# Attention in nine chunks: queries cast early, GpSimd's weight parts last, reciprocals taken before their transpose, and P*V's two parts later in TensorE's order

## The chip, the cores and the metric

The kernel runs on one core of one Trainium2 chip. The metric is the device time of one execution in microseconds. A core has five engines that run side by side and wait for each other through semaphores: TensorE (PE in the profile; its weight loads are PEld), VectorE (DVE), ScalarE (ACT), GpSimd (POOL) and SyncE (SP, which here issues all DMAs in one queue).

## The reference, cut to what matters

Three blocks follow each other: block-causal attention, a gated feed-forward layer with a token shift, and a mixer over tokens and channels. The change is in the attention.

```
scores = (q @ k.T) / sqrt(64)                 # 4 x 8 heads, 576 rows, head size 64
scores = where(row // 64 >= col // 64, scores, -1e9)
scores = scores - max(scores)
attn = exp(scores)
attn = attn / (sum(attn) + 1e-9)
attn_out = attn @ v
```

## The kernel before, in words

Two heads make a pair, and 16 pairs (0 to 15) go through the attention one after the other. A pair's 576 query rows are cut into nine chunks j = 0 to 8 of 64 rows of either head, 128 rows together. Chunk j sees 64(j+1) keys, so nothing that is masked is computed.

To keep precision at the matmul's reduced type, each operand is split into a high part (a cast, `QH`, `KH`) and a low part (the difference, `QL`, `KL`), and a product is three matmuls: high by high, high by low, low by high. The queries' high parts are cast by VectorE (`queries_hi`), all 1152 columns of a pair at once; the low parts are subtracted by GpSimd (`queries_lo`, the helper `low`, L931). `keys` makes the keys' scaled high and low parts on GpSimd (L940, L942, L931). GpSimd also subtracts an eighth of the feed-forward weights in each loop round (`weights_lo`), after VectorE has cast them (`weights_hi`, L622, at the end of VectorE's odd steps).

For a chunk, TensorE makes the scores (`scores`, L351), VectorE their negated maximum (`maximum`, L567), ScalarE the exponential and the row sum (`exponentials`, L812). TensorE then transposes the probabilities in groups g = 0 to 7 (`turn`, L368), ScalarE copies the transposes to SBUF (`keep_turned`, L835), and TensorE multiplies them by V in two parts: `weigh_front` (L390, chunks 0 to 5) and `weigh_back` (L404, chunks 6 to 8). VectorE multiplies the results by the inverse sums and stores them (`keep_front`, `keep_back`).

The inverse sums take a way of their own. The nine row sums of a pair stand in nine columns of `SUM`. TensorE transposes them to nine rows of 128 (`turn_sums`, L378); VectorE adds 1e-9 and takes the reciprocal there (`inverse_sums`, L577 and L579); SyncE writes the rows to DRAM and fetches them again, spread over 64 partitions for each head (`inverses`), into `SPREAD`.

The order on each engine is written out by hand, by `step(it, s, ...)` on TensorE, VectorE and ScalarE. The step of pair p (p = 2 it + s) turns and weighs pair p while it makes scores, maxima and exponentials of pair p+1 and, on VectorE, casts the queries of pair p+2; `weigh_back`, `keep_front` and `keep_back` in it are those of pair p-1. On TensorE, group g is followed by the scores that `FOLLOWING` names: 0 and 1, 2 and 3, 4, 5, 6, 7, none, 8. Scores of chunk 0 wait for the pair's `QL` and `KL`; each later chunk waits for the exponential that frees its PSUM bank. In SyncE's one queue the loads of queries and keys (after the `QL` that frees their buffers), V, the inverses and the weights follow each other in a fixed order.

Of the kernel before, what the change touches and what calls it, by code (L numbers as in the profile page):

```python
# [26 lines left out]
P = 128  # L27
# [33 lines left out]
def program(nc, qT, kT, v, mu_k, mu_r, w_kr, w_v, w_t1, w_t2, w_c1, w_c2, const, out):  # L61
    with ExitStack() as ctx:
# [3 lines left out]
        def at(name, offset, shape, dt=F32):  # L66
            return nc.alloc_sbuf_tensor_at(name, [P] + shape, dt, offset=base + offset)

        def sem(name):
            return ctx.enter_context(nc.semaphore(name))  # L70
# [67 lines left out]
        IDR = at("IDR", o + 512, [P], F32R)  # L138
        SUMG = at("SUMG", o + 1024, [P])
        RINV = at("RINV", o + 1536, [P])  # L140
        MU = at("MU", o + 2048, [2, CD])
# [18 lines left out]
        s_ready, max_done, exp_done = sem("s_ready"), sem("max_done"), sem("exp_done")  # L160
        sums_turned, guard_done, rinv_done = sem("sums_turned"), sem("guard_done"), sem("rinv_done")
        inverse_out = sem("inverse_out")
# [66 lines left out]
        def _(sp):  # L229
# [6 lines left out]
            def next_keys_queries(it, s):  # L236

                pair = it * 2 + s
                sp.wait_ge(q_lo, pair - 1)
                keys_queries(it, s)  # L240
# [6 lines left out]

            def inverses(it, s):

                pair = it * 2 + s
                sp.wait_ge(rinv_done, pair + 1)
                sp.wait_ge(x_back_done, pair - 1 + XB_FREE)
                sp.dma_start(inverse[s].rearrange("h (j q) -> j h q", q=BLOCK),
                             RINV[0:NB, :].rearrange("p (h q) -> p h q", h=2)).then_inc(inverse_out, 16)
                sp.wait_ge(inverse_out, pair * 16 + 16)
                for h in range(2):
                    sp.dma_start(SPREAD[s][DH * h:DH * h + DH, :],
                                 inverse[s, h:h + 1, :].to_broadcast([DH, S])).then_inc(spread_in[s], 16)
# [17 lines left out]
            with sp.Fori(1, PAIRS // 2 - 1) as it:  # L277
                next_keys_queries(it, 1)
                values(it - 1, 1)
                inverses(it - 1, 0)  # L280
                next_keys_queries(it + 1, 0)
                values(it, 0)
                inverses(it - 1, 1)
                weights(it)
            next_keys_queries(PAIRS // 2 - 1, 1)
            values(PAIRS // 2 - 2, 1)
            inverses(PAIRS // 2 - 2, 0)
            values(PAIRS // 2 - 1, 0)
            inverses(PAIRS // 2 - 2, 1)
            weights(PAIRS // 2 - 1)  # L290
            values(PAIRS // 2 - 1, 1)
            for s in range(2):
                inverses(PAIRS // 2 - 1, s)

# [31 lines left out]
        def _(pe):  # L326
# [44 lines left out]

            def turn_sums(it, s):

                pair = it * 2 + s
                pe.wait_ge(exp_done, pair * 9 + 9 + E_FREE)
                pe.wait_ge(x_back_done, pair - 1 + XB_FREE)
                nc.tensor.matmul(PS[0:NB, 7, 2 * P:3 * P], SUM[:, s, 0:NB], IDF[:, :], start=True, stop=True).then_inc(sums_turned, 1)  # L378

# [29 lines left out]
            def step(it, s, before, more):  # L409

                for g in range(8):
                    turn(it, s, g)
                    for j in FOLLOWING[g] if more else ():
                        scores(*ahead(it, s, 1), j)
                    if g == 1:
                        turn_sums(it, s)
                    if g == 2 and before:
                        pe.wait_ge(guard_done, it * 2 + s + 1)
                        weigh_back(*before)
                    if g == 4:  # L420
                        weigh_front(it, s)
# [130 lines left out]
        def _(dve):  # L552
            def alone(dst, src):

                return nc.vector.tensor_reduce(dst, src.unsqueeze(len(src.shape)), AX_X, ALU.max)

            def queries_hi(it, s):

                dve.wait_ge(q_in[s], it * 16 + 16)  # L560
                if later(it):
                    dve.wait_ge(s_ready, (it * 2 + s) * 9 - 9)
                alone(QH[:, s, :, :, :], QR[:, s, :, :, :]).then_inc(q_hi, 1)

# [6 lines left out]
            def inverse_sums(it, s):  # L571

                n = it * 2 + s + 1
                dve.wait_ge(sums_turned, n)
                if later(it) or s:
                    dve.wait_ge(inverse_out, n * 16 - 16)
                nc.vector.tensor_scalar(SUMG[0:NB, :], PS[0:NB, 7, 2 * P:3 * P], 1e-9, None, ALU.add).then_inc(guard_done, 1)  # L577
                dve.wait_ge(guard_done, n)
                nc.vector.reciprocal(RINV[0:NB, :], SUMG[0:NB, :]).then_inc(rinv_done, 1)  # L579

# [43 lines left out]
            def step(it, s, before, more, casts):  # L624
                nxt, then = ahead(it, s, 1), ahead(it, s, 2)
                for j in range(NB):
                    if more:
                        maximum(*nxt, j)
                    if j == 3:
                        inverse_sums(it, s)  # L630
                    if j == 4 and before:
                        keep_front(*before)
                    if j == 5 and before:
                        keep_back(*before)
                    if casts and j == 6:
                        queries_hi(*then)
                if s:
                    weights_hi(it)
# [6 lines left out]
            for z in zeros:  # L645
# [5 lines left out]
                                           op0=ALU.mult, op1=ALU.subtract).then_inc(first_key_lo, 1)  # L651
            dve.wait_ge(q_hi, 1)
            nc.vector.tensor_tensor(QL[:, 0, :, :, :], QR[:, 0, :, :, :], QH[:, 0, :, :, :].bitcast(F32),
                                    ALU.subtract).then_inc(q_lo, 1)
            dve.wait_ge(const_in, 16)
            nc.vector.tensor_copy(IDR[:, :], IDF[:, :]).then_inc(const_ready, 1)
            for j in range(NB):
                maximum(0, 0, j)
                if j == 2:
                    queries_hi(0, 1)  # L660
            dve.sem_inc(x_front_done, XF_FREE)
# [141 lines left out]
        def _(act):  # L803
# [61 lines left out]
            act.wait_ge(q_in[0], 16)  # L865
            nc.scalar.copy(QH[:, 0, :, :, :], QR[:, 0, :, :, :]).then_inc(q_hi, 1)
            for j in range(NB):
# [61 lines left out]
        def _(pool):  # L929
# [16 lines left out]
            def queries_lo(it, s):  # L946
                pool.wait_ge(q_hi, it * 2 + s + 1)
                low(QL[:, s, :, :, :], QR[:, s, :, :, :], QH[:, s, :, :, :], q_lo)
# [12 lines left out]
            with pool.Fori(0, PAIRS // 2 - 1) as it:  # L961
                keys(it + 1, 0)
                queries_lo(it + 1, 0)
                keys(it + 1, 1)
                weights_lo(it)
                queries_lo(it + 1, 1)
            weights_lo(PAIRS // 2 - 1)
# [82 lines left out]
```

## Time and profile before

| | |
|---|---|
| median of 3 runs | 900.17 us (899.0 to 900.75) |
| profiled execution | 898.89 us |
| its span, first to last instruction | 897.1 us |
| mean granted TensorE clock | 0.964 |
| TensorE busy | 820.3 us (91%) |
| VectorE busy | 368.3 us (41%) |
| ScalarE busy | 266.6 us (30%) |
| GpSimd busy | 265.3 us (30%) |
| attention, up to its last step | the first 252 us |
| feed-forward stages | from 272 us to the end |

Busy shares are means over stages of different kinds. In the feed-forward stages TensorE works almost without a gap. In the attention it does not: there the order of the steps and the waits between engines set the time, and the granted clock of TensorE falls at times below 1.

### The profile page before, as it was taken

To read this page: it belongs to the slowest core of one execution; us is meant where nothing else is said; L and a number is where in the kernel's file an instruction comes from. 1 tells how busy PE (TensorE), PEld (TensorE's weight loads), DVE (VectorE), ACT (ScalarE), POOL (GpSimd) and SP (SyncE) were. 2 spreads that over 40 slices of the span, in tenths; PEclk is the share of its full clock that TensorE was granted. 3 is DMA by queue.
4 is the path that set the end of the run, shared out by engine and by line. 5 is a ranking of instruction groups with operands and counts; after the bars stand their busy time and mean duration, and the time that the engine had idled before them with its cause. 6 is when DMAs were issued, how large, how long until landed. Compare 5 with 4: busy or idle time off the path is not lost.

```text
span 897.1 us, 14088 instructions
## 1 busy us (share of the span) xinstructions
PE 820.3 (91%) x4848; PEld 748.8 (83%) x4848; DVE 368.3 (41%) x641; ACT 266.6 (30%) x661; POOL 265.3 (30%) x199
## 2 busy tenths in 40 slices
PE   6696696687669999999999999999999999999998
PEld 5575575566549898988989898899999999999998
DVE  6464464464466554454545726223131212222120
ACT  5554464464343322323232142121020201011010
POOL 4544536536235433343434578000000000000000
PEclk9888898798799999999999999999999999999999
DMA  6333333432112000000000330000000000000000
GB/s 221 106 120 108 126 102 98 132 122 66 56 41 80 1 0 0 0 0 0 0 0 0 140 141 1 0 0 1 36 0 0 35 0 35 0 35 0 35 0 35
DMA packets 25811, 41.99 MB, mean 47 GB/s; under 512 B 3649, under 2 KB 14657, under 8 KB 25793
## 3 DMA queue, kind: packets, MB, share of 16 engines
q1 hardware_dynamic: 25792, 41.77, 13.9%
q8 instruction: 9, 0.15, 0.1%
q14 instruction: 10, 0.07, 0.0%
HBM read 36.97 MB, written 4.79 MB: 47 GB/s over the span
## 4 chain that ended last, share of the span: by engine, by line
PE 78%; POOL 8%; issue 8%; DVE 4%; ACT 1%; DMA 0%; POOLq 0%; DVEq 0%; SPq 0%; ACTq 0%
PE PS L333 66%; PE PS L351 5%; POOL QL L931 4%; PE PS L368 3%; PE PS L404 2%; PE PS L390 1%; DVE XSL L728 1%; PE PS L503 1%; POOL KL L931 1%; POOL WV_LO L931 1%; POOL KR L942 1%; POOL KH L940 1%; DVE XSH L726 1%; DVE WKR_HI L622 0%; DMA QR<-in_qT 0%
## 5 line engine op out<-in xcount | busy, mean ns | idle before, releaser
L351 PE MATMUL PS<-KH,QH 128*128 128x288 f32 (+8 forms) x160 | 64.3, 402 | 62.8 <-POOL QL L931 54.6
L567 DVE TENSOR_REDUCE NMAX<-PS 128x1 f32<-128x64 f32 (+2 forms) x144 | 69.5, 485 | 118.8 <-PE PS L351 117.6
L925 ACT ACTIVATE HH<-PS 128x384 fp32r<-128x384 f32 x72 | 35.4, 492 | 239.1 <-PE PS L333 239.1
L333 PE MATMUL PS<-UH,C_HI 128*128 128x384 f32 x288 | 96.2, 334 | 0.0
L333 PE MATMUL PS<-UL,C_HI 128*128 128x384 f32 x288 | 96.2, 334 | 0.0
L333 PE MATMUL PS<-UH,C_LO 128*128 128x384 f32 x288 | 96.2, 334 | 0.0
L333 PE MATMUL PS<-HH,C_LO 128*128 128x384 f32 x288 | 96.2, 334 | 0.0
L333 PE MATMUL PS<-HH,C_HI 128*128 128x384 f32 x288 | 96.2, 334 | 0.0
L333 PE MATMUL PS<-HL,C_HI 128*128 128x384 f32 x288 | 96.2, 334 | 0.0
L835 ACT COPY PT<-PS 128x512 f32<-128x512 f32 (+3 forms) x128 | 62.9, 493 | 107.0 <-PE PS L368 106.3
L351 PEld LDWEIGHTS PS<-KH,QH 128*128 128x128 f32 x160 | 35.6, 222 | 66.8 <-issue 60.6
L778 DVE SCALAR_TENSOR_TENSOR HL<-PS,HH 128x384 fp32r<-128x384 f32 x72 | 40.2, 558 | 120.1 <-ACT HH L925 120.1
L812 ACT ACTIVATE PR<-PS,NMAX 128x64 f32<-128x64 f32 (+2 forms) x144 | 76.0, 532 | 9.9 <-DVE NMAX L567 9.6
L368 PE MATMUL PS<-IDF,PR 128*128 128x128 f32 x400 | 70.1, 296 | 6.2 <-ACT PT L835 6.2
L931 POOL TENSOR_TENSOR K2L<-RB,K2H 128x384 fp32r<-128x384 f32 x48 | 49.4, 1029 | 74.7 <-ACT K2H L880 74.7
L931 POOL TENSOR_TENSOR XL<-RB,XH 128x384 fp32r<-128x384 f32 x48 | 51.8, 1100 | 61.2 <-ACT XH L846 61.2
L333 PE MATMUL PS<-XH,WKR_HI 128*128 128x384 f32 x192 | 64.3, 335 | 0.0
L333 PE MATMUL PS<-XH,WKR_LO 128*128 128x384 f32 x192 | 64.2, 334 | 0.0
L333 PE MATMUL PS<-XL,WKR_HI 128*128 128x384 f32 x192 | 64.2, 334 | 0.0
L368 PEld LDWEIGHTS PS<-IDF,PR 128*128 128x128 f32 x400 | 47.5, 149 | 18.2 <-issue 13.4
L786 DVE TENSOR_TENSOR XU<-PS,XU 128x384 f32 (+1 forms) x24 | 12.6, 557 | 121.2 <-PE PS L333 121.2
L333 PE MATMUL PS<-WV_HI,K2H 128*128 128x512 f32 x144 | 56.0, 389 | 0.0
(104 smaller groups left out, 1810.7 us busy)
## 6 DMA issues: line engine op xcount, KB each, us to landing
QR<-in_qT SPq DMA_DIRECT2D x16, 576.0 KB, 4.3
C_RAW<-in_w_c SPq DMA_DIRECT2D x2, 3072.0 KB, 10.6
KR<-in_kT SPq DMA_DIRECT2D x16, 288.0 KB, 2.8
SPREAD<-inverse SPq DMA_DIRECT2D x32, 144.0 KB, 2.9
VB<-in_v SPq DMA_DIRECT2D x16, 256.0 KB, 2.6
out<-XU SPq DMA_DIRECT2D x5, 768.0 KB, 3.3
WKR_RAW<-in_w_kr SPq DMA_DIRECT2D x8, 384.0 KB, 3.6
WV_RAW<-in_w_v SPq DMA_DIRECT2D x8, 256.0 KB, 3.8
```

The costliest lines, as they stand in the source:

```text
L333: last = nc.tensor.matmul(o, a, b, start=start and i == 0, stop=stop and i == n - 1)
L351: last = nc.tensor.matmul(PS[:, bank + c, 0:hi - lo], q[:, s, j, :, :].rearrange("p h q -> p (h q)"), k[:, s, lo:hi], start=n == 0, stop=n ...
L368: last = nc.tensor.matmul(PS[:, 4 + g % 2, P * n:P * n + P], PR[:, first:first + P], IDF[:, :], is_transpose=True, start=True, stop=True)
L390: last = nc.tensor.matmul(PS[DH * h:DH * h + DH, 6, P * b:3 * P], VB[:, s, b, DH * h:DH * h + DH], turned[:, :, h, :], start=b == 0, stop= ...
L404: last = nc.tensor.matmul(PS[DH * h:DH * h + DH, 7, (0 if b < 4 else 2 * BLOCK):HT], VB[:, s, b, DH * h:DH * h + DH], turned[:, :, h, :], ...
L567: nc.vector.tensor_reduce(NMAX[:, j:j + 1], scores_of(s, j), AX_X if width(j) <= 512 else mybir.AxisListType.XY, ALU.max, negate=True).the ...
L778: nc.vector.scalar_tensor_tensor(out=HL[:, f, :], in0=PS[:, f % 3, 0:TILE], scalar=0.0, in1=HH[:, f, :].bitcast(F32), op0=ALU.max, op1=ALU ...
L786: nc.vector.tensor_tensor(ys, PS[:, 4 + d, 0:TILE], ys, ALU.add).then_inc(y_done, 1)
L812: nc.scalar.activation(dst, scores_of(s, j), ACT.Exp, bias=NMAX[:, j:j + 1], accum_out=SUM[:, s, j:j + 1]).then_inc(exp_done, 1)
L835: nc.scalar.copy(dst, src).then_inc(pt_ready, 1)
L925: nc.scalar.activation(HH[:, f, :], PS[:, f % 3, 0:TILE], ACT.Relu).then_inc(h_hi, 1)
L931: nc.gpsimd.tensor_tensor(dst, src, hi.bitcast(F32), ALU.subtract).then_inc(done, 1)
```

## The change

Queries are cast in two parts (chunks 0 to 3, then 4 to 8), after the maxima 1 and 3 of a step instead of after 6. GpSimd subtracts a round's weights after the second pair's queries instead of before them. The reciprocals are taken from the nine columns of sums before the transpose (128 rows of 9 instead of 9 rows of 128), after maximum 2; the guard is added by an instruction that also writes a sum, which nothing reads. TensorE transposes the inverses after group 2 (the sums before: after group 1), and VectorE copies them to a new buffer `TURNED` after maximum 4. `weigh_back` comes after group 3 instead of 2 and waits for that copy (`rinv_kept`) instead of for `guard_done`; `weigh_front` after group 5 instead of 4. `keep_front` comes after maximum 3 instead of 4, `keep_back` after 6 instead of 5. SyncE issues the write of the inverses ahead of V and their fetch behind it. One identity cast becomes a reduction over one element, as the queries' casts already are. The last rounds, outside the loop, change in the same way.

```
         IDR = at("IDR", o + 512, [P], F32R)
-        SUMG = at("SUMG", o + 1024, [P])
-        RINV = at("RINV", o + 1536, [P])
+        SUMG = at("SUMG", o + 1024, [2, 10])
+        RINV = at("RINV", o + 1120, [2, 10])
+        TURNED = at("TURNED", o + 1536, [P])
         MU = at("MU", o + 2048, [2, CD])
...
         s_ready, max_done, exp_done = sem("s_ready"), sem("max_done"), sem("exp_done")
-        sums_turned, guard_done, rinv_done = sem("sums_turned"), sem("guard_done"), sem("rinv_done")
+        guard_done, rinv_done = sem("guard_done"), sem("rinv_done")
+        rinv_turned, rinv_kept = sem("rinv_turned"), sem("rinv_kept")
         inverse_out = sem("inverse_out")
...
-            def inverses(it, s):
+            def inverses_out(it, s):
...
                 pair = it * 2 + s
-                sp.wait_ge(rinv_done, pair + 1)
+                sp.wait_ge(rinv_kept, pair + 1)
                 sp.wait_ge(x_back_done, pair - 1 + XB_FREE)
                 sp.dma_start(inverse[s].rearrange("h (j q) -> j h q", q=BLOCK),
-                             RINV[0:NB, :].rearrange("p (h q) -> p h q", h=2)).then_inc(inverse_out, 16)
-                sp.wait_ge(inverse_out, pair * 16 + 16)
+                             TURNED[0:NB, :].rearrange("p (h q) -> p h q", h=2)).then_inc(inverse_out, 16)
+
+            def inverses_in(it, s):
+
+                sp.wait_ge(inverse_out, (it * 2 + s) * 16 + 16)
                 for h in range(2):
...
                 next_keys_queries(it, 1)
+                inverses_out(it - 1, 0)
                 values(it - 1, 1)
-                inverses(it - 1, 0)
+                inverses_in(it - 1, 0)
                 next_keys_queries(it + 1, 0)
+                inverses_out(it - 1, 1)
                 values(it, 0)
-                inverses(it - 1, 1)
+                inverses_in(it - 1, 1)
                 weights(it)
...
-            def turn_sums(it, s):
+            def turn_inverses(it, s):
...
                 pair = it * 2 + s
-                pe.wait_ge(exp_done, pair * 9 + 9 + E_FREE)
+                pe.wait_ge(rinv_done, pair + 1)
                 pe.wait_ge(x_back_done, pair - 1 + XB_FREE)
-                nc.tensor.matmul(PS[0:NB, 7, 2 * P:3 * P], SUM[:, s, 0:NB], IDF[:, :], start=True, stop=True).then_inc(sums_turned, 1)
+                nc.tensor.matmul(PS[0:NB, 7, 2 * P:3 * P], RINV[:, s, 0:NB], IDF[:, :], start=True, stop=True).then_inc(rinv_turned, 1)
...
                         scores(*ahead(it, s, 1), j)
-                    if g == 1:
-                        turn_sums(it, s)
-                    if g == 2 and before:
-                        pe.wait_ge(guard_done, it * 2 + s + 1)
+                    if g == 2:
+                        turn_inverses(it, s)
+                    if g == 3 and before:
+                        pe.wait_ge(rinv_kept, it * 2 + s + 1)
                         weigh_back(*before)
-                    if g == 4:
+                    if g == 5:
                         weigh_front(it, s)
...
-            def queries_hi(it, s):
+            def queries_hi(it, s, part):
...
                     dve.wait_ge(s_ready, (it * 2 + s) * 9 - 9)
-                alone(QH[:, s, :, :, :], QR[:, s, :, :, :]).then_inc(q_hi, 1)
+                js = slice(0, 4) if part == 0 else slice(4, NB)
+                alone(QH[:, s, js, :, :], QR[:, s, js, :, :]).then_inc(q_hi, 1)
...
                 n = it * 2 + s + 1
-                dve.wait_ge(sums_turned, n)
+                dve.wait_ge(exp_done, n * 9 + E_FREE)
+                nc.vector.tensor_scalar(SUMG[:, s, 0:9], SUM[:, s, 0:9], 1e-9, 0.0, ALU.add, ALU.add,
+                                        accum_out=SUMG[:, s, 9:10]).then_inc(guard_done, 1)
+                dve.wait_ge(guard_done, n)
+                nc.vector.reciprocal(RINV[:, s, 0:9], SUMG[:, s, 0:9]).then_inc(rinv_done, 1)
+
+            def keep_inverses(it, s):
+
+                n = it * 2 + s + 1
+                dve.wait_ge(rinv_turned, n)
                 if later(it) or s:
                     dve.wait_ge(inverse_out, n * 16 - 16)
-                nc.vector.tensor_scalar(SUMG[0:NB, :], PS[0:NB, 7, 2 * P:3 * P], 1e-9, None, ALU.add).then_inc(guard_done, 1)
-                dve.wait_ge(guard_done, n)
-                nc.vector.reciprocal(RINV[0:NB, :], SUMG[0:NB, :]).then_inc(rinv_done, 1)
+                nc.vector.tensor_copy(TURNED[0:NB, :], PS[0:NB, 7, 2 * P:3 * P]).then_inc(rinv_kept, 1)
...
                         maximum(*nxt, j)
-                    if j == 3:
+                    if casts and j in (1, 3):
+                        queries_hi(*then, j // 2)
+                    if j == 2:
                         inverse_sums(it, s)
-                    if j == 4 and before:
+                    if j == 3 and before:
                         keep_front(*before)
-                    if j == 5 and before:
+                    if j == 4:
+                        keep_inverses(it, s)
+                    if j == 6 and before:
                         keep_back(*before)
-                    if casts and j == 6:
-                        queries_hi(*then)
                 if s:
...
                                            op0=ALU.mult, op1=ALU.subtract).then_inc(first_key_lo, 1)
-            dve.wait_ge(q_hi, 1)
+            dve.wait_ge(q_hi, 2)
             nc.vector.tensor_tensor(QL[:, 0, :, :, :], QR[:, 0, :, :, :], QH[:, 0, :, :, :].bitcast(F32),
...
             dve.wait_ge(const_in, 16)
-            nc.vector.tensor_copy(IDR[:, :], IDF[:, :]).then_inc(const_ready, 1)
+            alone(IDR[:, :], IDF[:, :]).then_inc(const_ready, 1)
             for j in range(NB):
                 maximum(0, 0, j)
-                if j == 2:
-                    queries_hi(0, 1)
+                if j in (1, 3):
+                    queries_hi(0, 1, j // 2)
             dve.sem_inc(x_front_done, XF_FREE)
...
             act.wait_ge(q_in[0], 16)
-            nc.scalar.copy(QH[:, 0, :, :, :], QR[:, 0, :, :, :]).then_inc(q_hi, 1)
+            nc.scalar.copy(QH[:, 0, :, :, :], QR[:, 0, :, :, :]).then_inc(q_hi, 2)
             for j in range(NB):
...
             def queries_lo(it, s):
-                pool.wait_ge(q_hi, it * 2 + s + 1)
+                pool.wait_ge(q_hi, it * 4 + 2 * s + 2)
                 low(QL[:, s, :, :, :], QR[:, s, :, :, :], QH[:, s, :, :, :], q_lo)
...
                 keys(it + 1, 1)
+                queries_lo(it + 1, 1)
                 weights_lo(it)
-                queries_lo(it + 1, 1)
             weights_lo(PAIRS // 2 - 1)
...
             pool.wait_ge(s_ready, 9 * PAIRS)
```

## Rows read from the trace of the kernel before

**Rows 1.** Waits from 24.83 to 252.36 us: total, times, longest.

```profile
PE PS L351 <- POOL QL L931: 54.6, 14, 7.3
POOL QL L931 <- DVE QH L555: 48.7, 7, 7.9
```

**Rows 2.** Windows: stretch, length, busy us per engine, PEclk, DMA share, GB/s.

```profile
13.00:36.90 23.90, 23.16 (x172) 18.32 (x170) 15.90 (x31) 18.58 (x59) 11.59 (x8) 1.00 0.45 138
24.83:252.36 227.53, 172.89 (x1249) 138.90 (x1247) 110.97 (x230) 117.75 (x365) 103.54 (x67) 0.86 0.32 104
109.09:116.59 7.50, 7.50 (x44) 6.22 (x44) 3.61 (x10) 2.59 (x10) 3.54 (x3) 0.59 0.33 118
123.50:128.27 4.77, 4.77 (x44) 3.99 (x44) 3.46 (x10) 3.69 (x13) 3.54 (x3) 1.00 0.52 183
```

**Rows 3.** Timeline of GpSimd, 136 to 146 us: start, us, what.

```profile
136.25 1.80 POOL L931 TENSOR_TENSOR WKR_LO<-WKR_RAW,WKR_HI  x1 [9.06 <-DVE WV_HI L622]
...
139.23 2.61 POOL L931 TENSOR_TENSOR QL<-QR,QH 128x1152 fp32r<-128x1152 f32 x1
...
144.25 1.41 POOL L931 TENSOR_TENSOR KL<-KR,KH 128x576 fp32r<-128x576 f32 x1
```

**Rows 4.** Timeline of TensorE, steps 0 and 1, 14.9 to 36.9 us.

```profile
14.96 0.38 PE L368 MATMUL PS<-IDF,PR 128*128 128x128 f32 x2
...
16.84 0.36 PE L351 MATMUL PS<-KH,QH 128*128 128x192 f32 x1
...
26.82 0.33 PE L351 MATMUL PS<-KH,QH 128*128 128x192 f32 x1
...
28.93 1.64 PE L404 MATMUL PS<-PT,VB 128*64 128x192 f32 x20
30.50 0.55 PE L368 MATMUL PS<-IDF,PR 128*128 128x128 f32 x3
...
31.41 0.60 PE L368 MATMUL PS<-IDF,PR 128*128 128x128 f32 x4
...
36.52 0.39 PE L368 MATMUL PS<-IDF,PR 128*128 128x128 f32 x2
```

**Rows 5.** VectorE's groups by shape, 24.8 to 252 us: busy us, mean ns.

```profile
L555 DVE TENSOR_REDUCE QH<-QR 128x1152 fp32r<-128x1152 f32 x13 | 17.5, 1343 | 0.0
L579 DVE RECIPROCAL RINV<-SUMG 9x128 f32<-9x128 f32 x14 | 13.2, 941 | 0.5
L567 DVE TENSOR_REDUCE NMAX<-PS 128x1 f32<-128x576 f32 x14 | 10.6, 758 | 9.0 <-PE PS L351 9.0
...
L577 DVE TENSOR_SCALAR SUMG<-PS 9x128 f32<-9x128 f32 x14 | 3.9, 278 | 1.2 <-PE PS L378 1.1
...
L622 DVE CAST WKR_HI<-WKR_RAW x6 | 3.3, 550 | 0.0
L600 DVE TENSOR_TENSOR XU<-PS,SPREAD 128x384 f32 x6 | 3.2, 529 | 0.0
L567 DVE TENSOR_REDUCE NMAX<-PS 128x1 f32<-128x64 f32 x14 | 3.1, 225 | 51.0 <-PE PS L351 51.0
L622 DVE CAST WV_HI<-WV_RAW x6 | 2.5, 421 | 0.0
```

**Rows 6.** Timeline of VectorE, 10.4 to 18.3 us.

```profile
10.47 1.34 DVE L555 TENSOR_REDUCE QH<-QR 128x1152 fp32r<-128x1152 f32 x1
11.73 0.81 DVE L567 TENSOR_REDUCE NMAX<-PS 128x1 f32<-128x256 f32 x2
...
17.46 0.80 DVE L567 TENSOR_REDUCE NMAX<-PS 128x1 f32<-128x192 f32 x2 [0.87 <-PE PS L351]
```

**Rows 7.** Timeline of all engines, last attention step, 257.9 to 261.9 us.

```profile
257.92 1.80 POOL L931 TENSOR_TENSOR WKR_LO<-WKR_RAW,WKR_HI 128x768 fp32r<-128x768 f32 x1 [19.25 <-DVE WV_HI L622]
258.27 1.67 DVE L693 TENSOR_SCALAR RA<-XU,MU 128x384 f32<-128x384 f32 x1 [0.35 <-DVE OMU L673]
...
261.40 0.41 DVE L693 TENSOR_SCALAR RA<-XU,MU 128x384 f32<-128x384 f32 x1
```

More of the change, by code:

```diff
@@ L278, in _ @@
                 next_keys_queries(it, 1)
+                inverses_out(it - 1, 0)
                 values(it - 1, 1)
-                inverses(it - 1, 0)
+                inverses_in(it - 1, 0)
                 next_keys_queries(it + 1, 0)
+                inverses_out(it - 1, 1)
                 values(it, 0)
-                inverses(it - 1, 1)
+                inverses_in(it - 1, 1)
                 weights(it)
             next_keys_queries(PAIRS // 2 - 1, 1)
+            inverses_out(PAIRS // 2 - 2, 0)
             values(PAIRS // 2 - 2, 1)
-            inverses(PAIRS // 2 - 2, 0)
+            inverses_in(PAIRS // 2 - 2, 0)
+            inverses_out(PAIRS // 2 - 2, 1)
             values(PAIRS // 2 - 1, 0)
-            inverses(PAIRS // 2 - 2, 1)
+            inverses_in(PAIRS // 2 - 2, 1)
             weights(PAIRS // 2 - 1)
+            inverses_out(PAIRS // 2 - 1, 0)
             values(PAIRS // 2 - 1, 1)
-            for s in range(2):
-                inverses(PAIRS // 2 - 1, s)
+            inverses_in(PAIRS // 2 - 1, 0)
+            inverses_out(PAIRS // 2 - 1, 1)
+            inverses_in(PAIRS // 2 - 1, 1)
             sp.wait_ge(tok_zero, 2)
```

## Prediction

> **What bounds the kernel now.** I read the chain of waits first, then the table of waits for the attention stretch, then the table by windows, then each engine's timeline. One wait stands out: of all engines only TensorE is the bound, and in attention it waits 14 times, 54.6 us in all, for GpSimd's `QL` [rows 1]. Call step p the pass of `step` that turns pair p's probabilities and scores pair p+1, and count its time from E, the start of the transpose that follows the last score of the step before. Steps 1 to 14 take 227.53 us, 16.25 us each, at a mean granted clock of 0.86 [rows 2]. Long waits (up to 7.3 us, the mean of the 14 is 3.9) alternate with short ones: in one step of two, `QL` stands on GpSimd behind the weights' low parts, which wait for VectorE's casts after the step's last maximum; weights, `QL` and keys then follow each other without a gap [rows 3]. In the other it waits for VectorE's `QH`, cast after the seventh maximum.
>
> **What the change does to that wait.** `QH` is cast in two parts after maxima 1 and 3, so it is ready early in the step, and `QL` no longer stands behind the weights. The chain of GpSimd in an even step (the one that begins with weights) becomes: weights cast by VectorE at about E+1.76 (below), 0.2 to react, 2.98 us for the two weight parts (136.25 to 139.23), 6.43 for `QL` and the three key operations (139.23 to the end at 145.66; their order turns round, not their sum) [rows 3], 0.1 to TensorE: E+11.5. Scores of the next pair come due 0.2 after the next E, so the wait is gone if a step takes more than 11.3 us. In an odd step nothing stands before the keys and the chain ends near E+7.
>
> **What is late next: two waits.** (1) Score 2 waits for the exponential of chunk 8 of the pair before (L351's wait on `exp_done`, j−2). Step 0 has no wait for `QL` and shows it: E is 14.96, score 2 starts at 16.84, E+1.88 [rows 4]. It stays so, since its links (maximum 8, exponential 8) are not moved. From score 2 of step 1 to the next E is 36.52−26.82 = 9.70 us at full clock [rows 4], so without any other wait a step takes 11.58.
>
> (2) P*V's second part (`weigh_back`) now waits for `rinv_kept`, which VectorE gives after maximum 4, and VectorE has new work ahead of it. TensorE's own work from score 2 up to there: scores 2 and 3, turn 2, score 4 and a 9-column turn, 28.93−26.82 = 2.11; turn 3 and score 5, 31.41−30.50 = 0.91 [rows 4]. So it is ready at 1.88+3.02 = E+4.90. The rest is 1.57 for the part itself and 36.52−31.41 = 5.11 behind it: 6.68.
>
> VectorE, odd step. Instructions in a row start 0.08 before the one ahead ends (10.47+1.34 against 11.73 [rows 6]). Reductions cost (758−225)/512 = 1.04 ns a column, from 64 and 576 columns [rows 5]; `QH` as a whole is 1343 ns for 1152, so its parts of 512 and 640 columns are 0.68 and 0.81, or 0.60 and 0.73 in a row. Maximum 2 can start at 17.46−14.96 = E+2.50 [rows 6]; the first cast, after maximum 1, is done before. Then: maximum 2, 0.28; the reciprocals, 0.45; maximum 3, 0.34; second cast 0.73; `keep_front` 0.52 (529 ns [rows 5] and a 2-column one); maximum 4, 0.36; `keep_inverses` 0.28, as the 9x128 read of PSUM before [rows 5]; 0.08 to react. Sum 3.04: E+5.54. The part waits 0.64, and the step takes 5.54+6.68 = 12.22.
>
> Even step: after maximum 8 (0.2 behind the last score, 0.67 long in a row) the weights' casts stand first, 550 and 421 ns [rows 5], 0.81 in a row, to E+1.68 (with the tail of the last, 1.76). Maxima 0 and 1 take 0.36, the first cast 0.60: maximum 2 at E+2.64 and the part at E+5.68; step 12.36. Step 14 casts nothing: VectorE is early there and the step takes 11.58.
>
> The reciprocals are the one price that no row gives. Before, sum and reciprocal of 9x128 took 278 and 941 ns [rows 5]; now they are 128x9 from SBUF. Below: two instructions like the reduction of 64 columns, less 55 columns, 225−57 = 168 ns each, about 0.3 in all. Above: what they took before, 1.24. With 9 columns instead of 128 they are near the low end; I take 0.45, an accumulator's read included. Could they be free? No, VectorE has no idle time between maxima 2 and 4 in this sum. The high end adds 0.8 to 13 steps, 10 us; the low end takes off 2.
>
> **Edits at nothing.** SyncE: the send of the inverses now stands before the V load and its fetch after it, and V is queued behind `rinv_kept`. Both are done by about E+12, and P*V's first part wants V in the next step at about E+9, `keep_front` the fetched factors at E+4: some 4 us or more of cover; without it TensorE would stand in its first P*V part. Queries and keys of pair p+2 are loaded once `QL` of pair p is done, a step and more ahead. P*V's first part later in the order: transposes and scores are only exchanged, and ScalarE's copy of the last transposes hangs on turn 6, which still stands just ahead of the last score. The copy of the identity and the split of the first cast fall within the first pair's maxima; `QL` of pair 1 still ends near 14.6. Nothing of the feed-forward stages is touched.
>
> **The sum.** Steps 1 to 14: 7×12.22 + 6×12.36 + 11.58 = 171.28, against 227.53: 56.25 us less. The last step, where P*V's second part waits for the same copy before the mixing can begin, loses about 0.6. The profiled execution took 898.89 (span 897.1, 1.8 around it): 898.89−56.25+0.6 = 843.2; the median of the runs, 900.17, is 1.3 above that execution, so 844.
>
> **Rivals.**
> *GpSimd holds the reciprocals' first instruction* (12 in 100). A `tensor_scalar` on SBUF took 1.67 us instead of 0.41 while GpSimd worked: it began at 258.27, and ended 0.2 after `WKR_LO` did [rows 7]. `inverse_sums` has such an instruction, at E+2.8. In an odd step the third key operation runs then, to about E+4.1: 1.35 late; in an even one `WKR_LO`, to E+3.8: 0.9. All of it falls on the wait (2): 7×1.35+6×0.9 = 15 us, 859. Against it: a `QH` reduction ran its 1.34 at 10.47 [rows 6] beside GpSimd's first keys, and this form writes a sum as well, so it may not be the same case. The Trainium skill (SBUF — State Buffer, "Who interferes with whom") says which operations take the port pair that VectorE shares with GpSimd: copies and `tensor_scalar`, but not the form that also writes out its accumulator, and never a reduction on this chip. The 1.67 agrees with the first half; no run here shows the accumulating form yet. By that page the time would be the forecast's.
>
> *Wait (2) does not arise* (12 in 100): if VectorE reaches the copy 0.7 earlier, every step takes 11.58, 162.1 in all: 834. For it: reductions whose data lay ready were up to 0.06 shorter; against: five such gains would be needed at once.
>
> *`QL` stays the last* (9 in 100), so that the change doesn't do what it says: the margin in even steps is 12.36−11.3, about 1 us. If GpSimd is later by one more operation of 2.6 us, seven even steps lose 1.6: 855. Against it: its rows repeat to a hundredth.
>
> **How the numbers follow.** The forecast itself, 844, holds 64 in 100, with 838 to 851 as its own range. From 833 (no wait) to 859 (held instruction, or the upper bound of the reciprocals) no more than 2 in 10 is left out. Within 0.2% of 900 is about what a measurement of this kernel can't tell from no change, and no case ends there but by chance, 1 in 100; faster 96, slower 3.
>
> **What would show it.** The wait of TensorE for `QL` gone but for the first; a granted clock of 1.00 in every step; E to E at 12.2 and 12.4; score 2 at E+1.9; about 0.65 us of waiting ahead of each second P*V part, for the copy `TURNED`; `QH` in rows of 0.68 and 0.81; the reciprocal pair under 0.5. Wrong would be: a first instruction of `inverse_sums` of over 1 us, a `QL` that ends after the last score, or a clock of 0.6 anywhere between steps 1 and 14.

## The result and the profile after

The changed kernel takes 845.56 us (median of 4 runs, 844.85 to 846.59) against 900.25 for the kernel before (4 runs): a ratio of 0.9395, 95% interval 0.9379 to 0.9412. The profiled execution took 845.61, its span is 843.8 at a mean granted clock of 0.994. The span before was 897.1, so 53.3 us are to be found.

The windows of the changed kernel (stretch, length, busy us of each engine, granted clock, DMA share, GB/s): steps 1 to 14, the last step with the stretch up to the feed-forward part, and the rest; then one even and one odd step.

```profile
25.59:196.78 171.19, 160.16 (x1248) 126.17 (x1247) 96.55 (x271) 115.55 (x365) 103.73 (x66) 1.00 0.44 138
196.78:218.39 21.61, 12.16 (x81) 8.38 (x79) 14.90 (x27) 8.20 (x20) 9.64 (x9) 0.80 0.04 15
218.39:843.80 625.41, 621.12 (x3425) 589.37 (x3424) 224.98 (x353) 126.06 (x235) 139.73 (x112) 1.00 0.06 21
...
86.91:99.33 12.42, 11.42 (x91) 9.01 (x90) 7.29 (x21) 8.26 (x27) 9.37 (x6) 1.00 0.48 157
99.33:111.44 12.11, 11.44 (x91) 9.00 (x90) 6.66 (x18) 8.25 (x27) 6.36 (x4) 1.00 0.43 139
```

Against [rows 2], steps 1 to 14 go from 227.53 to 171.19, 56.34 less. TensorE's idle time falls from 54.64 (227.53−172.89) to 11.03: 43.6 us. Its busy time falls from 172.89 to 160.16 with as many matmuls but one: 12.7 us, at a clock of 0.86 before and 1.00 now. The other three stretches give a little back: the start up to step 1 is 25.59 for 24.83 (+0.76), the last step with what follows it 21.61 for 19.86 (+1.75), the rest 625.41 for 624.88 (+0.53). −56.34+3.04 = −53.3.

The waits of TensorE in steps 1 to 14 (engine, line, for what: total, times, longest) are now these two alone; the `QL` row of [rows 1], 54.6 us, is gone:

```profile
PE PS L415 <- DVE TURNED L598: 7.0, 13, 0.7
PE PS L362 <- ACT PR L833: 4.0, 14, 0.3
```

They are the two that the prediction named, (2) and (1). 7.0+4.0 is the whole idle time of 11.03. The timeline of TensorE shows where they stand in an even step (E = 86.91) and in an odd one (E = 99.33):

```profile
86.91 0.38 PE L379 MATMUL PS<-IDF,PR 128*128 128x128 f32 x2
...
88.86 0.36 PE L362 MATMUL PS<-KH,QH 128*128 128x192 f32 x1 [0.33 <-ACT PR L833]
...
92.61 1.64 PE L415 MATMUL PS<-PT,VB 128*64 128x192 f32 x20 [0.67 <-DVE TURNED L598]
...
99.33 0.38 PE L379 MATMUL PS<-IDF,PR 128*128 128x128 f32 x2
...
101.21 0.36 PE L362 MATMUL PS<-KH,QH 128*128 128x192 f32 x1 [0.25 <-ACT PR L833]
...
104.71 1.64 PE L415 MATMUL PS<-PT,VB 128*64 128x192 f32 x20 [0.42 <-DVE TURNED L598]
```

Score 2 begins at E+1.95 and E+1.88, the second P*V part at E+5.70 and E+5.38; it takes 1.64 in both, the full clock. VectorE's way to that part in the odd step, by its timeline:

```profile
101.82 0.36 DVE L579 TENSOR_REDUCE NMAX<-PS 128x1 f32<-128x192 f32 x1 [0.36 <-PE PS L362]
102.10 0.15 DVE L587 TENSOR_SCALAR_CACHE_REDUCE SUMG<-SUM 128x9 f32<-128x9 f32 x1
102.17 0.08 DVE L587 DVE_READ_ACCUMULATOR SUMG<-SUM 128x1 f32 x1
102.29 0.21 DVE L590 RECIPROCAL RINV<-SUMG 128x9 f32<-128x9 f32 x1
102.42 0.39 DVE L579 TENSOR_REDUCE NMAX<-PS 128x1 f32<-128x256 f32 x1
102.73 0.81 DVE L566 TENSOR_REDUCE QH<-QR 128x640 fp32r<-128x640 f32 x1
...
104.39 0.27 DVE L598 COPY TURNED<-PS 9x128 f32<-9x128 f32 x1
```

From the start of the guard to the start of maximum 3 pass 0.32 us. And GpSimd's, in the same two steps:

```profile
88.86 1.83 POOL L952 TENSOR_TENSOR WKR_LO<-WKR_RAW,WKR_HI  x1 [7.14 <-DVE WV_HI L641]
...
95.75 2.65 POOL L952 TENSOR_TENSOR QL<-QR,QH 128x1152 fp32r<-128x1152 f32 x1
...
102.03 1.42 POOL L952 TENSOR_TENSOR KL<-KR,KH 128x576 fp32r<-128x576 f32 x1
103.62 2.65 POOL L952 TENSOR_TENSOR QL<-QR,QH 128x1152 fp32r<-128x1152 f32 x1 [0.17 <-DVE QH L566]
```

The weights still wait 7.14 us for VectorE's cast, but the `QL` that TensorE wants at the head of this step no longer stands behind them, as it did in [rows 3]. The keys and the `QL` that do are for the pair after it, wanted only at the next E: that `QL` ends at 98.40, 0.93 before it.

### The profile page after: what moved, and what is told of

Same layout as the page of the kernel before. It is cut to its first block, busy times and chain, and to the rows that moved or that the text cites. A ratio compares the mean times of both kernels' runs of the same rounds, so it can differ in the third digit from the quotient of the medians.

```text
span 843.8 us, 14155 instructions
## 1 busy us (share of the span) xinstructions
PE 810.8 (96%) x4848; PEld 738.9 (88%) x4848; DVE 350.7 (42%) x688; ACT 264.6 (31%) x661; POOL 266.8 (32%) x199
## 3 DMA queue, kind: packets, MB, share of 16 engines
q1 hardware_dynamic: 25792, 41.77, 14.9%
## 4 chain that ended last, share of the span: by engine, by line
PE 89%; DVE 6%; issue 2%; ACT 1%; DMA 0%; DVEq 0%; POOL 0%; ACTq 0%; SPq 0%; POOLq 0%
PE PS L344 70%; PE PS L362 7%; PE PS L379 4%; PE PS L415 3%; PE PS L401 3%; DVE NMAX L579 1%; DVE XSL L749 1%; PE PS L514 1%; DVE XSH L747 1%; DMA QR<-in_qT 0%; DVE RA L714 0%; ACT PR L833 0%; DVE XU L622 0%; DVE TURNED L598 0%; PE PS L389 0%
## 5 line engine op out<-in xcount | busy, mean ns | idle before, releaser
L379 PE MATMUL PS<-IDF,PR 128*128 128x128 f32 x400 | 66.0, 283 | 7.1 <-ACT PT L856 7.1
L362 PE MATMUL PS<-KH,QH 128*128 128x288 f32 (+8 forms) x160 | 60.1, 376 | 12.3 <-DVE QL L674 8.0
L379 PEld LDWEIGHTS PS<-IDF,PR 128*128 128x128 f32 x400 | 44.5, 142 | 16.6 <-issue 9.6
L344 PE MATMUL PS<-WV_LO,K2H 128*128 128x512 f32 x144 | 56.0, 389 | 0.0
```

The source lines that it names most:

```text
L344: last = nc.tensor.matmul(o, a, b, start=start and i == 0, stop=stop and i == n - 1)
L362: last = nc.tensor.matmul(PS[:, bank + c, 0:hi - lo], q[:, s, j, :, :].rearrange("p h q -> p (h q)"), k[:, s, lo:hi], start=n == 0, stop=n ...
L379: last = nc.tensor.matmul(PS[:, 4 + g % 2, P * n:P * n + P], PR[:, first:first + P], IDF[:, :], is_transpose=True, start=True, stop=True)
```

## The experiments

Each was run with the kernel before beside it on the same chip (medians 900.38 for the first four, 900.58 for the next two, 901.03 for the last). The question was first whether the moved weight parts or the other edits bring the gain, then what the two new waits are worth. P*V's two later places, SyncE's order and the places of `keep_front` and `keep_back` were not tried one by one.

### The weights last, and nothing else

The kernel before with one line moved on GpSimd:

```
                 keys(it + 1, 1)
+                queries_lo(it + 1, 1)
                 weights_lo(it)
-                queries_lo(it + 1, 1)
```

> The kernel before with one edit: GpSimd's weight parts behind the second pair's queries. Theory (the gain is the long wait for QL and the slow clock behind it, and the edits on VectorE and TensorE only trade waits): every step now looks like step 1 of the kernel before, which had only the short wait: 36.52-24.83 = 11.69 us from E to E. Steps 1 to 14 take 163.7 us instead of 227.53: 898.89-63.8 = 835, 10 us below the changed kernel's 845.6. Rival (the early casts are needed for the gain): QL stays behind the late cast in every step, with a wait of over 2 us in each, 865 or more. Rival (all parts are needed together): no faster than the changed kernel, 846 or more.

837.72 us, ratio 0.9301 [0.9282, 0.9321]. One moved line brings more than the whole change does. Its windows, its waits and one step of its timeline:

```profile
26.30:189.93 163.63, 156.53 (x1248) 125.22 (x1247) 109.00 (x230) 117.73 (x365) 104.47 (x67) 1.00 0.46 144
```

```profile
PE PS L351 <- POOL QL L931: 7.1, 14, 0.5
```

```profile
97.30 0.29 PE L351 MATMUL PS<-KH,QH 128*128 128x64 f32 x1 [0.51 <-POOL QL L931]
```

All 14 steps take 11.69, the clock is 1.00, and `QL` is waited for by 0.5 us in every step, because `QH` is still cast after maximum 6. The 11.69 is the length that the steps behind a short wait had before. What it has over 835 lies outside of these steps: in the profiled execution (839.11) the first step began at 16.41 instead of 14.96, the last was 21.28 long (189.93 to 211.21) instead of 19.86, and the feed-forward part took 626.09 instead of 624.88.

### The other edits, without it

The changed kernel with GpSimd's old order.

```
                 keys(it + 1, 1)
-                queries_lo(it + 1, 1)
                 weights_lo(it)
+                queries_lo(it + 1, 1)
```

> The changed kernel with that one edit undone: GpSimd's weight parts stand ahead of the second pair's queries again. Theory: QL of odd pairs waits for the weights' casts again, so the even steps fall back to a wait of some 7.4 us and the slow clock behind it, 21.2 us from E to E as before (57.74-36.52), and the odd ones keep 12.1: 33.3 for two, 7 times 33.3 = 233 for steps 1 to 14, about 905. Rival (the early casts carry part of the gain by themselves): the wait shrinks to below 4 us and the clock stays at 1.00, 870 or less.

906.65 us, ratio 1.0075 [1.0058, 1.0092]: slightly slower than before, by 0.75%, which is clear of noise but small. Waits, windows and the place:

```profile
PE PS L362 <- POOL QL L952: 51.1, 7, 7.3
```

```profile
104.04:124.74 20.70, 13.07 (x92) 10.74 (x91) 7.76 (x21) 8.33 (x27) 11.89 (x7) 0.84 0.32 106
124.74:136.85 12.11, 11.45 (x91) 9.00 (x90) 6.66 (x18) 8.25 (x27) 3.72 (x3) 1.00 0.40 123
```

```profile
111.72 0.41 PE L362 MATMUL PS<-KH,QH 128*128 128x64 f32 x1 [7.30 <-POOL QL L952]
```

The early casts take away seven of the fourteen waits for `QL`, the short ones; the seven long ones stay, with the clock that they cost (0.84). The steps without a long wait take 12.11 or 12.22 where they took 11.69: that is wait (2), which the other edits make. Steps 1 to 14 last 232.58 against 227.53, 5.05 of the 6.3 us.

### What makes wait (2): the casts

Two kernels, both the changed one. In the first `QH` is cast whole after maximum 6, as before (`queries_all` is the old cast):

```
                         maximum(*nxt, j)
-                    if casts and j in (1, 3):
-                        queries_hi(*then, j // 2)
                     if j == 2:
                         inverse_sums(it, s)
...
                         keep_inverses(it, s)
+                    if casts and j == 6:
+                        queries_all(*then)
                     if j == 6 and before:
                         keep_back(*before)
```

> The changed kernel with the queries cast in one piece after maximum 6 again. Theory: the wait ahead of P*V's second part is made by the casts that stand ahead of it on VectorE; without them it is gone, and in its place comes a wait of about 0.8 us for QL at the head of each step, of which 0.6 falls on the wait for the exponential of chunk 8: about 11.9 us a step, 166.6 for steps 1 to 14 against 171.2, 841. Rival (early casts are a gain by themselves): the wait for QL costs more than it saves, 850 or more.

840.07 us, ratio 0.9334 [0.9318, 0.935]. In the second only the cast's second part is moved, behind the copy `TURNED`:

```
-                    if casts and j in (1, 3):
-                        queries_hi(*then, j // 2)
+                    if casts and j == 1:
+                        queries_hi(*then, 0)
...
                         keep_inverses(it, s)
+                        if casts:
+                            queries_hi(*then, 1)
```

> The changed kernel with the second part of the cast (chunks 4 to 8) moved behind the copy of the inverses, after maximum 4. Theory: VectorE reaches the copy 0.73 us earlier, the second part of P*V no longer waits (ready at E+4.9), and QL is still done by E+9 in odd and E+11.5 in even steps: 11.6 to 11.7 us a step, 163 for steps 1 to 14 against 171.2, 837.5. Rival (the second part waits for something else, such as ScalarE's last copy or the bank): unchanged, 845.

838.82 us, ratio 0.932 [0.9305, 0.9336]. The waits of the first, and a step of it; then the same two of the second (an odd and an even step):

```profile
PE PS L362 <- POOL QL L959: 6.9, 14, 0.5
```

```profile
96.62:108.51 11.89, 11.40 (x91) 8.92 (x90) 6.74 (x17) 8.27 (x27) 6.32 (x5) 1.00 0.47 135
```

```profile
PE PS L415 <- DVE TURNED L598: 0.4, 1, 0.4
```

```profile
95.87:107.65 11.78, 11.44 (x92) 9.01 (x91) 6.76 (x18) 8.23 (x27) 6.36 (x4) 1.00 0.46 140
107.65:119.35 11.70, 11.37 (x91) 9.04 (x90) 7.30 (x21) 8.16 (x27) 9.36 (x6) 1.00 0.50 168
```

A late cast brings the 0.5 us for `QL` back and takes wait (2) away: 5.5 us better in all. With the second part behind the copy both are gone, 6.7 us better; the steps take 11.70 and 11.78 where those with a wait of 0.5 for `QL` take 11.89. These short waits, 6.9 us in all, thus come to only 1.8 between the two kernels (166.43 against 164.65 for steps 1 to 14), since TensorE must wait for score 2's exponential right behind them, and whoever comes late to a wait waits less. That little is what early casts can bring, and the 0.73 us of the second one ahead of the copy was the price.

### Wait (1) filled with wait (2)'s work

P*V's second part needs nothing of the step's own pair. Here it stands in front of scores 2, where TensorE waits for an exponential, and the inverses are turned and copied behind it (a last wait for `rinv_kept` stands ahead of the very last second part):

```
+                    if g == 1 and before:
+                        pe.wait_ge(rinv_kept, it * 2 + s)
+                        weigh_back(*before)
                     for j in FOLLOWING[g] if more else ():
                         scores(*ahead(it, s, 1), j)
-                    if g == 2:
+                    if g == 3:
                         turn_inverses(it, s)
-                    if g == 3 and before:
-                        pe.wait_ge(rinv_kept, it * 2 + s + 1)
-                        weigh_back(*before)
...
-                pe.wait_ge(x_back_done, pair - 1 + XB_FREE)
+                pe.wait_ge(x_back_done, pair + XB_FREE)
...
+                    if j == 3 and before:
+                        keep_back(*before)
...
-                    if j == 3 and before:
+                    if j == 4 and before:
                         keep_front(*before)
-                    if j == 4:
+                    if j == 5:
                         keep_inverses(it, s)
-                    if j == 6 and before:
-                        keep_back(*before)
```

> The changed kernel with P*V's second part moved up behind turn 1, ahead of score 2; the inverses are turned after group 3 and copied after maximum 5, keep_back follows maximum 3, keep_front maximum 4. Theory (what is left in a step are two waits, 0.6 us ahead of score 2 for the exponential of chunk 8 and 0.5 to 0.7 us ahead of the second part): the second part's 1.6 us fill the first wait and the second is gone, so odd steps take TensorE's own 11.0 to 11.1 us and even ones about 11.4, where GpSimd's chain of 11.5 ends last: 158 for steps 1 to 14, 832. Rival (score 2's wait only moves elsewhere, to score 4 or to the copies of the transposes): 838 or more.

830.0 us (829.08 to 830.61), ratio 0.9215 [0.9199, 0.923]: the fastest of all, ahead of both kernels. The windows of an odd and of an even step:

```profile
92.62:103.91 11.29, 11.22 (x92) 8.94 (x90) 6.76 (x18) 8.15 (x27) 6.65 (x5) 1.00 0.39 126
103.91:115.04 11.13, 11.13 (x91) 9.00 (x90) 7.30 (x21) 8.19 (x27) 9.02 (x6) 1.00 0.62 195
```

Steps 1 to 14 take 157.00 us, where 158 was expected; no wait of TensorE is listed in them any more, and its rows fill 156.42. The split is not the expected one: odd steps were to take 11.0 to 11.1 and even ones 11.4. GpSimd's chain does end last, but what it costs falls at the head of the odd step:

```profile
90.30 2.65 POOL L953 TENSOR_TENSOR QL<-QR,QH 128x1152 fp32r<-128x1152 f32 x1
```

```profile
93.08 0.29 PE L362 MATMUL PS<-KH,QH 128*128 128x64 f32 x1
```

`QL` ends at 92.95, and score 0 begins behind it at E+0.46; in the even step it begins at E+0.13 (104.04). So attention is bound by TensorE's own work now, and for some 0.16 us of every second step still by GpSimd.

### The guard by a plain instruction

The rival of 859 needed the guard's `tensor_scalar` to be held by GpSimd. The accumulating form wasn't; here is the plain one, which writes the same nine columns:

```
-                nc.vector.tensor_scalar(SUMG[:, s, 0:9], SUM[:, s, 0:9], 1e-9, 0.0, ALU.add, ALU.add,
-                                        accum_out=SUMG[:, s, 9:10]).then_inc(guard_done, 1)
+                nc.vector.tensor_scalar(SUMG[:, s, 0:9], SUM[:, s, 0:9], 1e-9, None, ALU.add).then_inc(guard_done, 1)
```

> The changed kernel with the guard added by a plain tensor_scalar, which writes no sum. Theory (an operation of VectorE on SBUF that can be held by GpSimd is held here as the one of 1.67 us was): it waits for the running GpSimd operation, 1.3 us in odd steps (the third key operation) and 0.9 in even ones (the first weight part), and all of it lands on the wait ahead of P*V's second part: 14 to 15 us, 860. Rival (nine columns are not held, or the hold is covered): 845 or 844, as one short read less.

862.58 us, ratio 0.9575 [0.9559, 0.9591], 17.0 more than the changed kernel. VectorE and GpSimd by their timelines, an even and an odd step; VectorE's last row is from the last step, where GpSimd stands idle:

```profile
98.11 0.96 DVE L587 TENSOR_SCALAR SUMG<-SUM 128x9 f32<-128x9 f32 x1
...
111.25 1.37 DVE L587 TENSOR_SCALAR SUMG<-SUM 128x9 f32<-128x9 f32 x1
...
215.84 0.17 DVE L587 TENSOR_SCALAR SUMG<-SUM 128x9 f32<-128x9 f32 x1 [0.90 <-ACT PR L832]
```

```profile
97.20 1.83 POOL L951 TENSOR_TENSOR WKR_LO<-WKR_RAW,WKR_HI  x1 [8.79 <-DVE WV_HI L640]
...
111.18 1.41 POOL L951 TENSOR_TENSOR KL<-KR,KH 128x576 fp32r<-128x576 f32 x1
```

Both held guards end 0.03 to 0.04 us after GpSimd's subtraction does (99.07 against 99.03, 112.62 against 112.59), and beside an idle GpSimd the same instruction takes 0.17. In the changed kernel the accumulating form stood beside the same `KL` (102.03 to 103.45) and took 0.15. This is what the Trainium skill says (SBUF — State Buffer, "Who interferes with whom"): a plain `tensor_scalar` can take the port pair that VectorE shares with GpSimd, the form that also writes out its accumulator doesn't. The trace agrees on both, with 0.96 and 1.37 us against 0.15.

Not all of the hold lands on the wait ahead of P*V's second part, as was expected: that wait grows from 7.0 to 11.6 us in steps 1 to 14, and ahead of it TensorE now waits 8.5 us to transpose the inverses.

Two odd steps lost more. By windows, an odd step that did not, one that did, the even step behind it, and TensorE's slow part in the one that did:

```profile
53.73:67.06 13.33, 11.52 (x92) 9.00 (x90) 7.87 (x17) 8.45 (x27) 6.34 (x4) 1.00 0.38 120
...
80.29:95.24 14.95, 13.15 (x91) 10.13 (x90) 7.88 (x17) 8.44 (x27) 6.33 (x4) 0.89 0.34 116
95.24:108.49 13.25, 11.52 (x92) 9.02 (x90) 8.10 (x20) 8.45 (x27) 9.34 (x6) 1.00 0.43 144
...
86.88:90.00 3.12, 3.12 (x22) 2.40 (x23) 0.41 (x1) 0.49 (x2) 1.52 (x1) 0.53 0.01 1
```

Two such steps (14.95 and 15.05 against some 13.3) make 3.4 of the 17.4 us by which steps 1 to 14 are longer (188.58 against 171.19); the 14.0 that are left are the hold, near the 15 worked out for it: odd steps take 13.32 for 12.11 and even ones 13.25 for 12.42, and the guard took 1.22 and 0.81 longer.

### The reciprocals where they were

The changed kernel with the sums turned again, and guard and reciprocal on 9x128 after maximum 4; P*V's second part waits for the guard.

```
-                pe.wait_ge(rinv_done, pair + 1)
+                pe.wait_ge(exp_done, pair * 9 + 9 + E_FREE)
...
-                        pe.wait_ge(rinv_kept, it * 2 + s + 1)
+                        pe.wait_ge(guard_done, it * 2 + s + 1)
...
-                    if j == 2:
-                        inverse_sums(it, s)
...
-                        keep_inverses(it, s)
+                        inverse_sums(it, s)
```

> The changed kernel with the inverse sums made as before: the sums are turned after group 2, and the guard and the reciprocal are taken from nine rows of 128 after maximum 4, where the copy stands now; all else stays changed. Theory (what stands on VectorE between maximum 2 and the release of P*V's second part is paid one to one, and what stands behind it costs nothing): the three short instructions after maximum 2, 0.32 us in a row, go, and the reciprocal of 0.94 us falls behind the release: steps 1 to 13 are 0.32 shorter, 4.2 in all, 841.4. Rival (the short reciprocals are a gain, since VectorE has 0.6 us less to do in a step): slower than the changed kernel, 848 or more. If the short reciprocals matter nowhere: 845.6.

842.71 us, ratio 0.9359 [0.9338, 0.9379]: 2.85 less than the changed kernel, where 4.2 were expected. The two intervals touch; steps 1 to 14 show the difference, 168.67 against 171.19. Its wait in front of the second part, and VectorE between maxima 2 and 3 in an odd step:

```profile
PE PS L414 <- DVE SUMG L588: 4.4, 13, 0.5
```

```profile
100.27 0.81 DVE L578 TENSOR_REDUCE NMAX<-PS 128x1 f32<-128x192 f32 x2 [0.36 <-PE PS L361]
```

Its steps take 12.25 and 11.92, for 12.42 and 12.11: about 0.18 each, though VectorE has 0.32 less to do ahead of the copy. Two maxima back to back are 0.39+0.36 long when their data lie ready (by the shapes of the changed kernel, less the overlap of 0.08, 0.67); here they take 0.81, since maximum 3 has to wait for its score, whose last matmul ends at 100.61. The reciprocals had filled that gap.

## Why the prediction was right, step by step

The time, 845.56 against 844 (843.2 and 1.3 make 844.5), came by the way that the forecast gave.

**The wait for `QL` and its clock.** Right, and nearly all of the gain. The chain of GpSimd was put at E+11.5 and ended at E+11.49; the odd one at about E+7, and ended at E+6.94. The forecast gave the early cast a share in this. It has hardly any: the moved weight parts alone bring 837.72, and without them the other edits make the kernel slightly slower (906.65). That the wait cost twice is seen in the sum of steps 1 to 14: 43.6 us of idle time and 12.7 of slower work. The slow clock alone cost more than that: in the kernel with the one moved line the same matmuls fill 156.53 at 1.00, 16.4 less than before, and the other edits add 3.6 again. No run has the idle time without the lower clock, so that split rests on the rows alone.

**Wait (1).** Forecast E+1.88, found 1.88 and 1.95. Step 14, which has no other wait, was forecast at 11.58 and takes 11.74 (185.04 to 196.78).

**Wait (2).** Forecast E+5.54 and E+5.68, found E+5.38 and E+5.70; steps 12.22 and 12.36, found 12.11 and 12.42; all fourteen 171.28, found 171.19. In this agreement errors cancel. The reciprocals were taken at 0.45 and cost 0.32, near the low end of the bounds; maximum 4 was taken at 0.36 and cost 0.40. In the even step the copy ended at 92.12+0.27 = 92.39 and the part began 0.22 behind it, where the sum has 0.08. By shape, VectorE's rows of the changed kernel:

```profile
L566 DVE TENSOR_REDUCE QH<-QR 128x640 fp32r<-128x640 f32 x13 | 10.5, 809 | 0.0
L566 DVE TENSOR_REDUCE QH<-QR 128x512 fp32r<-128x512 f32 x13 | 8.9, 681 | 0.0
...
L590 DVE RECIPROCAL RINV<-SUMG 128x9 f32<-128x9 f32 x14 | 3.0, 215 | 0.5
L587 DVE TENSOR_SCALAR_CACHE_REDUCE SUMG<-SUM 128x9 f32<-128x9 f32 x14 | 2.1, 153 | 0.0
```

The casts' 681 and 809 ns are the 0.68 and 0.81 of the straight line through two maxima [rows 5]. One sentence of this step was wrong: "VectorE has no idle time between maxima 2 and 4 in this sum". It would have had some 0.14, as the run with the old reciprocals shows, and of the 0.32 only about 0.18 a step was paid.

**The edits at nothing.** No wait for V, for `SPREAD` or for the loads of queries and keys is among the waits of TensorE or VectorE in steps 1 to 14 (VectorE waits for scores alone), so SyncE's order cost nothing here.

**The last step.** Forecast +0.6, found +1.75. The store of the second part's result began at E+5.13 (201.91) where it began at E+4.32 before: 0.8. The sum had 0.6 for it, but for another reason: that the part waits for the copy. It does not (it begins at 200.22 without a wait); it stands one turn later in TensorE's order. The other 0.96 was not in the sum: it is the very last second part, 2.60 against 1.64, at a lower clock. The kernel with the one moved line has that too (3.04), so it is not owed to the wait. The last step by its rows, VectorE and TensorE:

```profile
201.91 0.36 DVE L633 TENSOR_TENSOR XU<-PS,SPREAD 128x192 f32<-128x192 f32 x1 [1.77 <-PE PS L415]
```

```profile
200.22 1.64 PE L415 MATMUL PS<-PT,VB 128*64 128x192 f32 x20
...
215.86 2.60 PE L415 MATMUL PS<-PT,VB 128*64 128x192 f32 x20 [2.39 <-ACT PT L856]
```

**The start.** Not in the sum, +0.76. It is not owed to the change as far as the traces show: the first step began at 14.64 to 16.41 in the nine kernels traced, and six of them, with the same start as the changed kernel (15.70), began at 14.64 to 15.44, on both sides of the 14.96 of before. With the feed-forward part's +0.53 and the 1.15 of the last step this is the 2.4 us by which the profiled execution, 845.61, missed the 843.2 of the sum.

**The rivals.** The held guard is real, but for the other form of the instruction; its price was 17.0, for 15 worked out, with the clock as the part that was not in it. That wait (2) does not arise would need VectorE's second cast moved: then it falls, and the time is 838.8. The forecast had 834 for that; 2.5 of the difference are the steps, which it took to be 11.58 where 11.7 to 11.8 was found. `QL` did not stay the last: in even steps it ended 0.93 before the next E, where a margin of about 1 us was forecast. That the clock falls everywhere did not happen: 1.00 in steps 1 to 14.

## What to carry to other kernels

Before taking a change as one thing, ask of each edit which wait of the bound engine ends earlier by it: here one moved line on an engine that was busy for 30% of the span brought the gain, and the other edits together cost 8 us. Most of that is one cast on VectorE that stood ahead of a hand-over that TensorE waits for: behind it, 6.7 us come back. A short wait right in front of another one is worth little to remove. Better than two short waits made shorter is work that is ready anyhow, put into one of them: that took the kernel to 830.

## What was not expected of the hardware

TensorE's clock fell to the lower level in two steps of the kernel with the plain guard, after waits of 0.25, 0.80 and 0.76 us in a row; in the changed kernel it stayed at 1.00 over all steps with waits of 0.33 and 0.67. The forecast's "such gaps do not cost the clock here" held for the changed kernel, but not in these two steps. The size of the waits does not decide it: five steps of the same kernel with the same three waits stayed at 1.00. What does is left open. And two instructions that add the same guard to the same nine columns differ by a factor of six to nine in time, 0.15 against 0.96 and 1.37 us, because of what another engine does meanwhile.
